# Value products of two attention heads in the two halves of the TensorE array, with row sums from added tiles

### What does this kernel compute?

```python
scores = scale * np.matmul(q, k.transpose(0, 1, 3, 2))
mask = block_i >= block_j
scores = np.where(mask, scores, -1000000000.0)
scores = scores - np.max(scores, axis=-1, keepdims=True)
attn = np.exp(scores)
attn = attn / (np.sum(attn, axis=-1, keepdims=True) + 1e-09)
return np.matmul(attn, v).astype(np.float32)
...
h = x @ w_in
g = np.maximum(h, 0.0) + np.log1p(np.exp(-np.abs(h)))
return (g @ w_out).astype(np.float32)
...
mask = top2[:, k] == e
h = np.maximum(x[mask] @ w1[e], 0.0)
out[mask] += top2_w[mask, k, None] * (h @ w2[e])
```

### What was edited?

The value tile of a head now has 64 columns, and its product goes to the partitions of its own half of the output bank. The value products of two heads are issued in turn, tile by tile, in every odd round. The row sums are made apart: for each head VectorE adds the second and third tile of exponentials to the first, GpSimd the fourth and fifth, and copies the first 128 columns; in the next even round `total` multiplies the summed tiles of both heads by a 64-column tile of ones, into the same bank, after ScalarE has copied the values to `o_sb`. `take_den` and `norm` then run once per pair over 128 partitions. There are three buffers of exponentials instead of two. ScalarE's rounding of q and k is done for two heads in odd rounds. The last pair's total, inverse and `norm` lie behind the first step of the dense layer.

```diff
@@ scalar @@
+            def take_values(j):
+                act.wait_ge(s_o, j + 1)
+                act.wait_ge(s_shift, min(2 * j + 4, HEADS))
+                wait(act, s_xT_sb, j)
+                act.activation(o_sb[:, :, :], o_ps, ACT.Copy).then_inc(s_o_sb, 1)
+
+            def take_den(j):
+                act.wait_ge(s_total, j + 1)
+                wait(act, s_xT_sb, j)
+                act.activation(den, o_ps, ACT.Ln, bias=tiny[:, :]).then_inc(s_den, 1)
+                act.wait_ge(s_den, j + 1)
+                act.activation(den, den, ACT.Exp, scale=-1.0).then_inc(s_inv, 1)
...
+            for r in range(-1, HEADS):
+                if r % 2 == 1:
+                    if r + 3 < HEADS:
+                        round_k(r + 3)
+                        round_q(r + 3)
+                        round_q_again(r + 3)
+                elif r >= 2:
+                    take_values((r - 2) // 2)
+                for g in range(3):
+                    if r % 2 == 0 and r >= 2 and g == 2:
+                        take_den((r - 2) // 2)
+                    if r + 1 < HEADS:
                         exp(r + 1, g)
-                if r + 4 < HEADS:
+                if r % 2 == 1 and r + 4 < HEADS:
                     round_k(r + 4)
                     round_q(r + 4)
                     round_q_again(r + 4)
@@ vector @@
+            def norm(j):
+
+                dve.wait_ge(s_inv, j + 1)
+                at = 2 * j // HPB * SEQ
+                dve.tensor_tensor(xT[:, j % KD, at:at + SEQ].rearrange("p (a n) -> p a n", a=2),
+                                  o_sb[:, :, :], den, ALU.mult).then_inc(s_xT_sb, 1)
+
+            def add_tiles(h):
+
+                p, total = probs(h), sums[:, h % PROBS, :]
+                dve.wait_ge(s_exp, 3 * h + 3)
+                if h >= PROBS:
+                    dve.wait_ge(s_total, pairs_done(h - PROBS))
+                dve.tensor_tensor(total[:, P:SEQ], p[:, P:SEQ], p[:, PT_AT[1]:PT_AT[1] + SEQ - P], ALU.add)\
+                   .then_inc(s_part, 1)
+                dve.wait_ge(s_part, 2 * h + 1)
+                dve.tensor_tensor(total[:, 2 * P:SEQ], total[:, 2 * P:SEQ], p[:, PT_AT[2]:PT_AT[2] + SEQ - 2 * P],
+                                  ALU.add).then_inc(s_part, 1)
...
-            for r in range(-2, HEADS + 1):
+            for r in range(-2, HEADS):
                 for n in range(QT):
                     if r + 2 < HEADS:
                         row_max(r + 2, n)
-                    if n == 1 and r >= 1:
-                        norm(r - 1)
+                    if n == 0 and r >= 0:
+                        add_tiles(r)
+                    if n == 1 and r % 2 == 1 and r >= 3:
+                        norm((r - 3) // 2)
                 if r + 2 < HEADS:
                     columns(r + 2)
                     shift(r + 2)
@@ gpsimd @@
+            def rest_of_sum(h):
+
+                p, total = probs(h), sums[:, h % PROBS, :]
+                pool.wait_ge(s_part, 2 * h + 2)
+                pool.tensor_tensor(total[:, 3 * P:SEQ], total[:, 3 * P:SEQ], p[:, PT_AT[3]:PT_AT[3] + SEQ - 3 * P],
+                                   ALU.add).then_inc(s_sums, 1)
+                pool.tensor_copy(total[:, 0:P], p[:, 0:P]).then_inc(s_sums, 1)
+                pool.wait_ge(s_sums, 3 * h + 2)
+                rows = SEQ - 4 * P
+                pool.tensor_tensor(total[0:rows, 4 * P:SEQ], total[0:rows, 4 * P:SEQ],
+                                   p[0:rows, PT_AT[4]:PT_AT[4] + rows], ALU.add).then_inc(s_sums, 1)
+
             for h in range(2, HEADS):
+                if h >= SLOTS:
+                    rest_of_sum(h - SLOTS)
                 low_parts(h)
@@ tensor @@
             def weigh(h, a, t):
 
                 q0, end = max(t * P, a * HALF), a * HALF + HALF
                 at = PT_AT[t] + q0 - t * P
-                return mm(o_ps[:, a, q0 - a * HALF:HALF], v_sb[:, h % SLOTS, t, :], probsT[:, h % 2, at:at + end - q0],
+                return mm(o_ps[own(h), a, q0 - a * HALF:HALF], v_sb[:, h % SLOTS, t, :], probs(h)[:, at:at + end - q0],
                           start=t == 0, stop=t == (2, QT - 1)[a])
+
+            def total(j):
+
+                pe.wait_ge(s_o_sb, j + 1)
+                pe.wait_ge(s_sums, 6 * j + 6)
+                for a in range(2):
+                    for h in (2 * j, 2 * j + 1):
+                        last = mm(o_ps[own(h), a, :], ones_v, sums[:, h % PROBS, a * HALF:a * HALF + HALF],
+                                  start=True, stop=True)
+                last.then_inc(s_total, 1)
...
-                if c:
-                    weigh_ready(r)
+                if r % 2 == 0 and r >= 2:
+                    total((r - 2) // 2)
                 if b:
                     column_scores(r + 1, 1)
...
-                wait(pe, s_xT_sb, min(r, HEADS))
                 if c:
+                    weigh_ready(r // 2)
                     for t in range(QT):
-                        weigh(r, 1, t)
+                        for h in (r - 1, r):
+                            weigh(h, 1, t)
                 if a:
+                    if r % 2 == 0:
+                        wait(pe, s_den, r // 2)
                     transpose_max(r + 2)
                 if c:
                     for t in range(3):
-                        last = weigh(r, 0, t)
+                        for h in (r - 1, r):
+                            last = weigh(h, 0, t)
                     last.then_inc(s_o, 1)
```

More of the change, by code:

```diff
@@ L32 @@
 SLOTS = 4
+PROBS = 3
 QW = QT * P
@@ L140, in build @@
             k_two = sb("k_two", [P, SLOTS, QW], FP32R, tmp)
-            v_sb = sb("v_sb", [P, SLOTS, QT, VW], FP32, tmp)
-            neg_max = sb("neg_max", [P, 2, QT], FP32, tmp)
-            max_cols = sb("max_cols", [P, 2, K_COL], FP32, tmp)
+            v_sb = sb("v_sb", [P, SLOTS, QT, DH], FP32, tmp)
+            sums = sb("sums", [P, PROBS, SEQ], FP32, tmp)
         with ExitStack() as tmp:
@@ L188, in build @@
             xs_lo = sb("xs_lo", [P, DM], FP32R, tmp)
+        with ExitStack() as tmp:
+            sb("hold_aux", [P, DM], FP32, tmp)
+            o_sb = sb("o_sb", [P, 2, HALF], FP32, tmp)
+            max_cols = sb("max_cols", [P, 2, K_COL], FP32, tmp)
+            neg_max = sb("neg_max", [P, 2, QT], FP32, tmp)
         x2 = sb("x2", [P, GT, XW], FP32)
@@ L215, in build @@
         h_sb = sb("h_sb", [P, EFF], FP32)
+        with ExitStack() as tmp:
+            probs_c = sb("probs_c", [P, PT_W], FP32, tmp)
         hT_hi = sb("hT_hi", [P, EFF], FP32R)
+        ones_v = h_sb[:, SEQ:SEQ + DH]
         den = h_sb[:, 0:SEQ].rearrange("p (a n) -> p a n", a=2)
@@ L260, in build @@
         s_inv = sem("s_inv")
+        s_part = sem("s_part")
+        s_sums = sem("s_sums")
+        s_o_sb = sem("s_o_sb")
+        s_total = sem("s_total")
         s_v_ones = sem("s_v_ones")
@@ L333, in own, with probs, pairs_done @@
             return slice(h % 2 * DH, h % 2 * DH + DH)
-        def rest(h):
-            return own(h + 1)
+        def probs(h):
+            return probsT[:, h % PROBS, :] if h % PROBS < 2 else probs_c[:, :]
+        def pairs_done(h):
+            return h // 2 + 1
         def early_of(t):
@@ L365, in load_v @@
             def load_v(h, s):
-                sp.dma_start(v_sb[:, s, 0:4, own(s)],
+                sp.dma_start(v_sb[:, s, 0:4, :],
                              v[h:h + 1, 0:4 * P, :].rearrange("a (t p) d -> p (a t) d", p=P)).then_inc(s_v[s], 16)
-                sp.dma_start(v_sb[0:SEQ - 4 * P, s, 4, own(s)],
+                sp.dma_start(v_sb[0:SEQ - 4 * P, s, 4, :],
                              v[h:h + 1, 4 * P:SEQ, :].rearrange("a s d -> (a s) d")).then_inc(s_v[s], 16)
@@ L381, in _ @@
             load_qk(1, 1)
[L382 to L385, removed]
+            for h in range(HEADS + 2):
+                if h - 2 >= SLOTS - 1:
+                    wait(sp, s_o, pairs_done(h - 2 - SLOTS))
+                    load_v(h - 2, (h - 2) % SLOTS)
                 if h + 2 < HEADS:
@@ L390, in _ @@
                 if h == 1:
-                    sp.wait_ge(s_v_ones, 5)
+                    sp.wait_ge(s_v_ones, 3)
                     for u in range(SLOTS - 1):
@@ L398, in _ @@
                     sp.dma_start(noise_sb[:, :, :], noise.rearrange("(t p) e -> p t e", p=P)).then_inc(s_small, 16)
-                if h % 4 == 1 and h >= 5:
+                if h % 4 == 1 and 5 <= h < HEADS:
                     load_pair(0, h // 4)
@@ L532, in _ @@
             split_chunk(0, CPW - 1)
+            for h in range(HEADS - SLOTS, HEADS):
+                rest_of_sum(h)
             def scatter(g):
@@ L549, in _ @@
                 if c == 10:
-                    pool.wait_ge(s_xT_sb, HEADS)
+                    pool.wait_ge(s_xT_sb, PAIRS)
                 split_chunk(1, c)
@@ L624, in exp @@
                 if g == 0:
-                    wait(act, s_o, h - 1)
```

(47 more changed lines are left out.)

### Where does the old version spend its time?

One profiled execution on the slowest core, in us unless ns is written; L12 is line 12 of the kernel. 1 busy time (PEld: TensorE's weight loads), 2 busy tenths in 40 slices (PEclk: granted clock), 3 DMA queues, 4 the chain that ended last, 5 costly groups with the idle time before them and its releaser, 6 DMA issues. The chain is left out here.

```text
span 1197.1 us, 20763 instructions
## 1 busy us (share of the span) xinstructions
PE 1158.4 (97%) x6347; PEld 1048.0 (88%) x6348; DVE 483.1 (40%) x1073; ACT 471.8 (39%) x861; POOL 493.3 (41%) x494
## 2 busy tenths in 40 slices
PE   5999999899999999999999989999999999999995
PEld 4899999799999999999999877888888888888884
DVE  6666666453454453544457353111111111111630
ACT  4777777543434344343433322222223222222221
POOL 6555555480010020200146358900544799803722
PEclk9999999999999999999999999999999999999998
DMA  5655544300000010100113274211514555113974
GB/s 143 187 171 166 162 140 123 120 28 1 1 36 18 0 53 0 53 0 8 46 71 115 97 252 148 71 44 44 182 47 175 170 198 184 44 44 115 343 210 71
DMA packets 84660, 122.09 MB, mean 102 GB/s; under 512 B 33408, under 2 KB 33408, under 8 KB 84608
## 3 DMA queue, kind: packets, MB, share of 16 engines
q1 hardware_dynamic: 65344, 78.35, 20.7%
q0 software_dynamic: 7168, 21.05, 5.8%
q10 hardware_dynamic: 12096, 22.03, 5.5%
HBM read 87.68 MB, written 33.72 MB: 101 GB/s over the span
## 5 line engine op out<-in xcount | busy, mean ns | idle before, releaser
L522 POOL TENSOR_TENSOR W<-raw,W 128x512 fp32r<-128x512 f32 x160 | 208.3, 1302 | 13.3
L520 POOL TENSOR_SCALAR W<-raw 128x512 fp32r<-128x512 f32 x160 | 101.4, 634 | 187.2 <-DMA raw<-w_all 185.8
L1031 DVE TENSOR_TENSOR hT_lo<-ps,hT_hi 128x512 fp32r<-128x512 f32 x82 | 52.8, 686 | 270.7 <-ACT hT_hi L730 270.7
L542 POOL DMA_INDIRECT x_sorted<-x,rows_of x30 | 30.3, 1011 | 288.4 <-DVE rows_of L982 277.0
L676 ACT ACTIVATE h_abs<-ps 128x384 f32<-128x384 f32 x96 | 47.3, 493 | 235.9 <-PE ps L1337 225.6
L1335 PE MATMUL ps<-x_hi,W 128*128 128x384 f32 x384 | 131.5, 342 | 2.7 <-DVE g_sb L917 1.4
L1422 PE MATMUL ps<-W,xs_hi 128*128 (+1 forms) x320 | 130.5, 408 | 2.9 <-DVE xs_lo L1025 2.7
L917 DVE SCALAR_TENSOR_TENSOR g_sb<-ps,h_abs 128x384 f32<-128x384 f32 x96 | 53.5, 558 | 196.4 <-ACT h_abs L680 195.1
L1448 PE MATMUL ps<-W,hT_hi 128*128 (+1 forms) x328 | 129.2, 394 | 2.1 <-DVE hT_lo L1031 2.1
L1449 PE MATMUL ps<-W,hT_hi 128*128 (+1 forms) x328 | 128.6, 392 | 0.0
L1337 PE MATMUL ps<-x_hi,W 128*128 128x384 f32 x384 | 128.5, 335 | 0.0
(11 more groups left out here) (228 smaller groups left out, 2329.8 us busy)
## 6 DMA issues: line engine op xcount, KB each, us to landing
raw<-w_all SPq DMA_DIRECT2D x80, 512.0 KB, 6.9
xs<-x_sorted ACTq DMA_DIRECT2D x40, 256.0 KB, 2.7
y_packed<-y_sb ACTq DMA_DIRECT2D x40, 256.0 KB, 2.0
q_raw<-qT SPq DMA_DIRECT2D x64, 144.0 KB, 2.9
k_raw<-kT SPq DMA_DIRECT2D x64, 144.0 KB, 3.0
out<-y_high SPq DMA_DIRECT2D x18, 256.0 KB, 5.9
y_packed<-zeros SPq DMA_DIRECT2D x17, 256.0 KB, 3.1
v_sb<-v SPq DMA_DIRECT2D x32, 128.0 KB, 2.2
```

What stands on the lines that cost most here:

```text
L522: pool.tensor_tensor(W[:, buf, 1, at], raw[buf][c // 2][:, c % 2, :], hi.bitcast(FP32), ALU.subtract).then_inc(s_w, 1)
```

### How long did it take before?

| | before |
|---|---|
| time, median of 3 runs (lowest to highest) | 1199.73 us (1197.34 to 1203.69) |
| profiled execution: its time / its span | 1198.86 / 1197.1 us |
| PE busy | 1158.4 us (97%) |
| PEld busy (weight loads) | 1048.0 us (88%) |
| DVE / ACT / POOL busy | 483.1 / 471.8 / 493.3 us |
| granted TensorE clock, mean | 0.99 |

### What did the forecast say?

The prediction took TensorE to bound the attention stage: 1199.7 us, less 29 us saved there (about 1.8 us per pair, 16 pairs), plus 13 us of waits, gave 1184 us, range 1166 to 1207.

### Did it help?

| | before | after |
|---|---|---|
| time, median of 4 runs (lowest to highest) | 1199.9 us (1197.34 to 1203.69) | 1231.55 us (1229.14 to 1233.64) |
| span of the profiled execution | 1197.1 us | 1227.4 us |
| first product of the dense layer starts | 238.5 us | 272.0 us |

A forecast was written before the change was run, and what follows sets the result against it.

The forecast's parts named there:

- The two halves of the array run side by side: Attention's value products on TensorE: two heads' products overlap, so a pair costs about 3.0 us instead of 5.8.
- The strongest way to the other side: Attention's value products: halves don't overlap, products of ones add about 2.0 us per pair; 32 us slower; slower had chance 0.21.
- VectorE's additions come to near 1 us: VectorE in rounds without value products: two more additions, 448 and 320 columns, near 1 us by 755 ns for 576.
- GpSimd gains about 1 us a head: GpSimd in attention: about 1 us more work per head on 3.8 us, said to fit within a head's 6.66 us.
- Products of ones about 1.0 us: TensorE in attention: the new products, four of 288 columns per pair, cost about 1.0 us side by side.
- waits about 0.8 us per pair: TensorE in attention: waits from uncovered row maxima, VectorE's additions and ScalarE's order, about 0.8 us per pair, 13 us in all.
- 16 us gained: Whole attention stage, 16 pairs: 29 us saved on TensorE, less 13 us of waits there.
- ScalarE's new order: ScalarE in attention: rounding for two heads before the exponentials every second round, a copy first otherwise; part of 0.8 us waits.

### Why was the prediction wrong?

The measured time is 1231.55 us, 31.7 us slower than before, where 1184 us were forecast. The main cause is that the additions for the row sums on VectorE, the second of them above all, and a cast of 5 columns behind them wait until the instruction that GpSimd is running ends. They stand in VectorE's queue between the row maxima that TensorE waits for. With GpSimd's low parts of q and k cut to 8 columns, and VectorE's work unchanged, the kernel took 1200.16 us; without the additions it took 1199.89 us. In both the dense layer starts at 241.2 us instead of 272.0. Each of the two gives back the 31 us: it takes both partners of the collision to lose them. The step of the prediction that failed is the price of these additions: about 1 us by their columns alone, with GpSimd's work beside them as if the two engines did not meet, and so waits on TensorE of 0.8 us per pair where the changed kernel has 2.67.

Point by point:

- *The two halves of the array run side by side, and two heads' value products fall from about 5.8 to 3.0 us.* Right. Products of two heads start 0.01 us apart, and with the transpose among them they take 3.29 us instead of 6.02 (in the kernel without additions; with them 0.39 us of waiting for the transpose come on top). The Trainium skill says this on the page "TensorEngine Tiling (Array Packing)", section "Tiling Modes": different tiles can load weights and multiply in parallel. The trace agrees.
- *The strongest way to the other side: the halves don't overlap, 1232 us.* The time came out at almost that number, by coincidence: the reason is refuted by the same records. A time that fits a rival is no evidence for it; the trace of the products is.
- *VectorE's additions come to near 1 us, by 755 ns for 576 columns.* This step failed. By their columns the price was about right: 0.62 and 0.49 us when GpSimd is idle. But it was taken from a multiplication that reads one operand from PSUM, which took 755 ns with GpSimd busy beside it. Additions with both operands in SBUF took 1.15 and 1.58 us in an odd round, and the cast 0.90 instead of 0.17; this is 2.4 us of waiting in that round. The odd round grew from 7.3 us without the additions to 9.4 us with them; the even round is 6.16 us in both. So the additions cost nothing in the rounds without value products, where the prediction had placed their cost.
- *GpSimd gains about 1 us a head, which fits.* This is the same error from the other side: busy times were compared engine by engine, each against the length of a round. For instructions that exclude each other they must be added. The Trainium skill states the exclusion on the page "SBUF — State Buffer", section "Who interferes with whom": a VectorE instruction with two SBUF inputs contends with a GpSimd instruction that reads SBUF, and the later one blocks until the first ends. The trace agrees: additions ended 0.48 and 0.34 us after GpSimd's instruction did.
- *Products of ones about 1.0 us, waits about 0.8 us per pair, and 16 us gained.* Both terms were too small even without the collision. With it TensorE's waits are 1.40 us for a row maximum, 0.39 us before the odd round's transpose and 0.88 us before the even round's, 2.67 us per pair instead of 0.8. VectorE ends all three; ScalarE's new order, the other reason given for waits, ends none of them in the trace. Without the additions the product of ones takes 1.33 us out of TensorE's stream, and the end of an even round, where no value products cover the wait for the last row maximum, costs 1.17 us more. With 0.36 us of small gaps among the odd round's scores that is a little more than the products save (2.73 us), so the kernel without any additions runs at 1199.89 us, no faster than before. Leaving out the product of ones as well gave 1178.55 us. Moving it to the end of the even round, where it covers that wait, gave 1192.86 us, and 1180.81 us when GpSimd's low parts were cut too.

In some pairs a further cost came on top. After a wait of 1.39 us the granted clock of TensorE (third column from the right below) was 0.77 from 132 to 136 us and 0.80 from 136 to 140 us, so for part of that time 1.2 instead of 2.4 GHz. After a wait of 1.40 us one pair earlier it had stayed at 1.00.

```profile
116.00:120.00 4.00, 2.60 (x25) 1.72 (x23) 3.96 (x7) 2.37 (x5) 3.43 (x5) 1.00 0.37 112
...
132.00:136.00 4.00, 2.80 (x16) 1.57 (x18) 3.93 (x8) 2.16 (x4) 3.35 (x6) 0.77 0.50 139
136.00:140.00 4.00, 4.00 (x33) 3.15 (x29) 1.56 (x3) 0.65 (x1) 3.19 (x3) 0.80 0.66 184
```

The first twenty records of the value products took 3.44 us there, where they took 2.12 at the full clock in the kernel without additions, and the pair 150.25 − 133.57 = 16.68 us instead of 15.55. Five pairs are like this one, so some 5 us of the 31 are lost in this way. With GpSimd's work cut the clock stayed at 1.00 from 60 to 220 us, so without the long waits this loss is not there; why only some pairs have it is open.

What wasn't tried is an order that keeps the row sums and keeps GpSimd's low parts apart from VectorE's instructions, such as ScalarE's rounding spread over both rounds again.

### What carries over to other kernels?

Before work goes to VectorE or GpSimd, list which VectorE instructions read two operands from SBUF or are casts, and add their time to GpSimd's as if both ran on one engine; busy shares of each alone hide it. Here such a sum, an estimate from the times without waits, is 9.9 us of GpSimd (four low parts of 1.40 or 1.42 us, 1.90 for splitting weights, 1.19 for each head's sums) and 3.7 us of VectorE (additions, multiplication, and the cast and subtraction of 5 columns): 13.6 us, where a pair took 13.3 us before. Look at the place in the queue as well: here a record of 0.49 us became 1.58 us just ahead of a row maximum that TensorE needed. And when work on the bounding engine is gathered into every second round, ask what covers the waits in the rounds that lost it.

### What was not expected of the hardware?

- Even tiny VectorE instructions wait until GpSimd's running instruction ends, and the wait is counted as busy: a cast of 5 columns took 0.90 us instead of 0.17, and an addition of 8 columns 0.67 us. The wait works both ways: GpSimd's low part of q took 1.68 us beside an addition that had begun first, and 1.42 us otherwise; its copy of 128 columns took 0.82 us beside the multiplication by the inverse, and 0.29 us otherwise.
- Take one wait away and another instruction inherits it: with additions of 8 columns the multiplication by the inverse rose from 0.83 to 1.385 us, and with the product of ones moved it rose from 0.76 to 2.01 us.
- Matmuls of 64 columns among matmuls of 128 leave small gaps. Into the products of ones the start-to-start time was 111.84 − 111.57 = 0.27 us, where the same matmul is followed after 0.18 us otherwise, and out of them 0.32 instead of 0.20 us. The Trainium skill's page "TensorEngine Tiling (Array Packing)", section "Tiling Modes", says that a change of the tiling mode drains the engine; these gaps of about 0.1 us agree with it, though no run here singles out the drain as their cause.
